# Paired score rows in a top-32 search, gate logits computed transposed, and operands of the second token cell mixed into the sums of the first

### What does this kernel compute?

```python
scores = (q @ k.T) / sqrt(D)                       # 16 heads of 576 x 576
kth = np.partition(scores, -32, axis=-1)[..., -32:-31]
scores = np.where(scores >= kth, scores, -1e9)     # keep the 32 largest of each row
attn = np.exp(scores - max); attn /= attn.sum(-1) + 1e-9
x = attn @ v                                       # as [1152, 512]
h = x @ w_in;  x = (h * sigmoid(h)) @ w_out
logits = x @ w_gate                                # [1152, 8]
P = np.exp(logits - logits.max())
for _ in range(8):
    P /= P.sum(1, keepdims=True) + 1e-9
    P /= P.sum(0, keepdims=True) + 1e-9
    P *= N / E
for e in range(8):
    out += P[:, e:e+1] * (np.maximum(x @ w1[e], 0) @ w2[e])
```

### What was edited?

Each score row of 576 is folded into two halves of 288: DVE writes the larger of each pair to `upper`, and POOL writes the smaller to `lower`, as the pair's sum less the larger, in 32-bit integer arithmetic on the bits. DVE searches `upper` for its 32 largest (four searches, three removals, as before but on 288 columns) and `lower` for its 16 largest (two searches, one removal), and finds the 32nd largest of the row as the largest of 17 minima of one sorted entry from each list. Two small operations of DVE go to ACT. The gate's logits are computed transposed, with the gate padded to 32 columns as the weights and 384 tokens as the moving operand, behind the first up cell, and turned back by three transposes behind the second. For the second token cell the sums get a place of their own (`x_sums_1`), and most of its operands are mixed between the first cells' sums. The rounds of the plan are laid out anew over the first two half experts.

```diff
+LT = 384
+GROUPED = 32 * (N // LT)
+MERGED = TOPK // 2 + 1
+PAIRED = 24
+LEAST = 15 + PAIRED + MERGED - 2
+MINS = LEAST + 2
...
# PE
                 need(pe, s_copied, tile)
+                need(pe, folded, tile)
...
+            def logits_by_expert():
+                pe.wait_ge(gate_in, 16)
+                pe.wait_ge(acc_added, KD * QUARTERS)
+                for a in range(KD):
+                    for j in range(N // LT):
+                        last = pe.matmul(ps_gate[REST * j:REST * (j + 1), 0:LT],
+                                         gate_raw[:, a, :],
+                                         x2[:, a, LT * j:LT * (j + 1)], start=a == 0, stop=a == KD - 1)
+                last.then_inc(logits_t_done, 1)
+
+            def logits_by_token():
+                pe.wait_ge(logits_t_copied, 1)
+                for i in range(LT // P):
+                    last = pe.transpose(ps_gate[:, GROUPED * i:GROUPED * (i + 1)],
+                                        logits_t[0:GROUPED, P * i:P * (i + 1)], ident[0:GROUPED, 0:GROUPED])
+                last.then_inc(logits_done, 1)
...
             def expert_up(he, cell):
-                if isinstance(he, int) and he == 0 and cell % 2 == 0:
-                    pe.wait_ge(xo_lo_done, PRODUCTS * (cell // 2 + 1))
# in product(), for each product i of the first half expert's cells 0 and 2
+                if isinstance(he, int) and he == 0 and f == 0:
+                    pe.wait_ge(xo_lo_done, PRODUCTS * c + X_ORDER[c].index(i) + 1)
...
-            pe.wait_ge(gate_in, 16)
-            pe.wait_ge(acc_added, KD * QUARTERS)
-            for t in range(TT):
-                last = logits_of(t)
-            last.then_inc(logits_done, 1)
-
             for cell in range(len(CELLS)):
                 expert_up(0, cell)
-                if cell >= 2:
-                    column_sums(cell - 2)
+                if cell == 0:
+                    logits_by_expert()
+                if cell == 1:
+                    logits_by_token()
...
# ACT
+            def scale_max(tile):
+                act.wait_ge(maxed, tile + 1)
+                act.mul(stats[:, tile % 2, 32:33], stats[:, tile % 2, 0:1], -(D ** -0.5)).then_inc(max_scaled, 1)
+
+            def guard_sum(tile):
+                st = stats[:, tile % 2, :]
+                act.wait_ge(exp_done, tile + 1)
+                act.activation(st[:, 36:37], st[:, 34:35], ACT.Identity, bias=guard[:, :]).then_inc(guarded, 1)
...
             w1_high(0, PRODUCTS - 1)
-            act.wait_ge(acc_added, KD * QUARTERS)
-            for place in range(2, PRODUCTS):
-                x_high(1, place)
-            act.wait_ge(xo_lo_done, 2 * PRODUCTS)
...
# DVE
+            def fold(tile):
+                dve.wait_ge(s_copied, tile + 1)
+                need(dve, lower_ready, tile - 1)
+                dve.tensor_tensor(upper[:, tile % 2, :], ps_s[:, 0, 0:KHALF], scores[:, tile % 3, KHALF:S],
+                                  ALU.max).then_inc(folded, 1)
+
             def search(tile, k):
...
                 dve.max(stats[:, tile % 2, 8 * k:8 * k + 8],
-                        scores[:, tile % 3, :] if k == 0 else rest[:, tile % 2, :]).then_inc(maxed if k == 0 else topped, 1)
+                        (upper if k == 0 else upper_left)[:, tile % 2, :]).then_inc(maxed if k == 0 else topped, 1)
...
+            def search_lower(tile, k):
...
+                dve.max(stats[:, tile % 2, LEAST - 8 * k:LEAST - 8 * k - 8:-1], lower[:, tile % 2, :]).then_inc(lower_topped, 1)
+
+            def remove_lower(tile):
+                dve.wait_ge(lower_topped, 2 * tile + 1)
+                dve.match_replace(lower[:, tile % 2, :], stats[:, tile % 2, LEAST - 7:LEAST + 1], lower[:, tile % 2, :],
                                   LOWEST).then_inc(dropped, 1)
+            def merge(tile):
...
+                pairs = st[:, 15:15 + 2 * PAIRED].rearrange("p (i j) -> p j i", i=2)[:, 0:MERGED, :]
+                dve.tensor_reduce(st[:, MINS:MINS + MERGED], pairs, AX.X, ALU.min).then_inc(merged, 1)
+
+            def least_kept(tile):
...
-                dve.tensor_scalar(st[:, 32:33], st[:, 0:1], -(D ** -0.5), None, ALU.mult)
-                dve.tensor_scalar(st[:, 33:34], st[:, TOPK - 1:TOPK], PENALTY, None, ALU.mult).then_inc(kth_ready, 1)
+                dve.tensor_scalar(st[:, MINS:MINS + MERGED], st[:, MINS:MINS + MERGED], PENALTY, None, ALU.mult, ALU.max,
+                                  accum_out=st[:, 33:34]).then_inc(kth_ready, 1)
...
             for step in STEPS:
                 if old:
                     search(step - 1, 2)
-                if 0 <= step - 3 < ALL:
-                    guard_sum(step - 3)
                 if new:
                     search(step, 0)
                 take_slice(slice_at(step - 1, 1))
...
                 if old:
                     remove(step - 1, 2)
+                    search_lower(step - 1, 0)
                 if new:
                     remove(step, 0)
                 if old:
                     search(step - 1, 3)
+                    remove_lower(step - 1)
                 if new:
                     search(step, 1)
                 if old:
-                    least_kept(step - 1)
+                    search_lower(step - 1, 1)
                 if new:
                     remove(step, 1)
+                if old:
+                    merge(step - 1)
+                if step + 1 < ALL:
+                    fold(step + 1)
+                if old:
+                    least_kept(step - 1)
                 take_slice(slice_at(step, 0))
...
+            cell_sums(0, 0)
+            x_sums(1, 2)
+            x_sums(1, 3)
+            x_low(1, 3)
+            x_low(1, 4)
+            cell_sums(0, 1)
+            x_low(1, 5)
+            x_low(1, 6)
             dve.wait_ge(logits_done, 1)
...
# POOL
+            def sum_pairs(tile):
+                pool.wait_ge(s_copied, tile + 1)
+                need(pool, lower_topped, 2 * (tile - 1))
+                pool.tensor_tensor(lower[:, tile % 2, :].bitcast(I32), scores[:, tile % 3, 0:KHALF].bitcast(I32),
+                                   scores[:, tile % 3, KHALF:S].bitcast(I32), ALU.add).then_inc(pair_summed, 1)
+
+            def take_upper(tile):
+                pool.wait_ge(pair_summed, tile + 1)
+                pool.wait_ge(folded, tile + 1)
+                pool.tensor_tensor(lower[:, tile % 2, :].bitcast(I32), lower[:, tile % 2, :].bitcast(I32),
+                                   upper[:, tile % 2, :].bitcast(I32), ALU.subtract).then_inc(lower_ready, 1)
...
             for step in STEPS:
                 if 0 <= step - 2 < ALL:
                     lower_scores(step - 2)
+                if step < ALL:
+                    sum_pairs(step)
+                    take_upper(step)
                 if step <= ALL:
                     split_pieces(pieces_at(step - 1, 0))
```

More of the change, by code:

```diff
@@ L18 @@
 F32R = mybir.dt.float32r
+I32 = mybir.dt.int32
 ALU = mybir.AluOpType
@@ L66 @@
 U2, U3, H22, H21, H12, P1 = range(6)
-X_ORDER = (0, 4, 6, 3, 1, 2, 5)
+X_ORDER = ((0, 4, 6, 3, 1, 2, 5), (0, 4, 3, 1, 2, 5, 6))
 X_SUMS = (3, 1, 2, 5)
@@ L88 @@
 KROWS = 96
+MERGED = TOPK // 2 + 1
+HIGHEST = 3.4028234663852886e38
+PAIRED = 24
+LEAST = 15 + PAIRED + MERGED - 2
+MINS = LEAST + 2
 PENALTY = 2.0 ** 94
@@ L239, in build @@
         ones = sb("ones", [P, 1])
-        stats = sb("stats", [P, 2, 37])
-        gate_raw = sb("gate_raw", [P, KD, E])
+        stats = sb("stats", [P, 2, MINS + MERGED])
+        guard = sb("guard", [P, 1])
+        gate_raw = sb("gate_raw", [P, KD, REST])
         plan = sb("plan", [P, TT, E])
@@ L250, in build @@
         plan_e = sb("plan_e", [P, TT])
+        logits_t = sb("logits_t", [P, LT])
         early = ExitStack()
@@ L260, in build @@
         scores = sb("scores", [P, 3, S], F32, early)
-        rest = sb("rest", [P, 2, S], F32, early)
+        upper = sb("upper", [P, 2, KHALF], F32, early)
+        upper_left = sb("upper_left", [P, 2, KHALF], F32, early)
         probs = sb("probs", [P, 2, KC * P], F32, early)
@@ L269, in build @@
         g_f32 = sb("g_f32", [P, GSLOTS, QT], F32, early)
+        lower = sb("lower", [P, 2, KHALF], F32, early)
         early.close()
@@ L277, in build @@
         parts_f32 = sb("parts_f32", [P, 6, QT])
+        before_h = ExitStack()
+        x_sums_1 = sb("x_sums_1", [P, UF, N], F32, before_h)
+        before_h.close()
         h_hi = sb("h_hi", [P, UF, N], F32R)
@@ L288, in build @@
         ps_up, ps_down, ps_gate = banks[:, 0:4], banks[:, 4:7], banks[:, 7, :]
+        ps_logits = ps_gate[:, 0:GROUPED * LT // P].rearrange("p (i j x) -> p j i x", j=N // LT, x=REST)[:, :, :, 0:E]
+        ps_sums = ps_gate[:, LT:LT + E]
         XO, RO = P, QT
@@ L297, in build @@
         guarded, rinv_ready = sem("guarded"), sem("rinv_ready")
+        folded, pair_summed, lower_ready = sem("folded"), sem("pair_summed"), sem("lower_ready")
```

(132 more changed lines are left out.)

19 lines of the change are left out of this document (8 added, 11 removed).

### Where does the old version spend its time?

How to read it: one execution, slowest core, us unless ns; L and a number is a source line. 1 busy time by engine, 2 the same in 40 slices (tenths; PEclk the granted TensorE clock), 3 DMA queues, 4 the chain that set the end, 5 groups by cost and what they waited for, 6 DMA issues and landing times.

```text
span 1274.7 us, 24228 instructions
## 1 busy us (share of the span) xinstructions
PE 1233.4 (97%) x8520; PEld 1086.0 (85%) x8520; DVE 812.0 (64%) x1952; ACT 524.7 (41%) x1144; POOL 515.1 (40%) x433
## 2 busy tenths in 40 slices
PE   6999999999999999999999999999999999999998
PEld 5778787887887899898898998998998998998997
DVE  5999999999999426873643543543543543543543
ACT  4876666667667433312312412412412412412410
POOL 2765434435334345525235235235235325325310
PEclk9999999999999997999999999999999999999999
DMA  5874655636536550112011011021011011011001
GB/s 132 272 259 152 255 203 187 230 111 235 199 117 240 222 202 34 41 60 66 2 66 67 0 66 66 0 66 66 0 66 66 0 66 66 0 66 66 0 0 74
DMA packets 72933, 130.18 MB, mean 102 GB/s; under 512 B 42016, under 2 KB 42016, under 8 KB 63648
## 3 DMA queue, kind: packets, MB, share of 16 engines
q1 hardware_dynamic: 72864, 129.27, 28.9%
HBM read 110.12 MB, written 19.14 MB: 101 GB/s over the span
## 4 chain that ended last, share of the span: by engine, by line
PE 77%; DVE 17%; ACT 2%; SPq 1%; POOL 1%; issue 1%; DMA 1%; DVEq 0%; ACTq 0%
PE banks L458 24%; PE banks L460 23%; PE banks L459 23%; DVE stats L956 7%; DVE rest L967 6%; PE banks L526 2%; PE banks L493 1%; PE banks L502 1%; PE banks L604 1%; DVE g_f L1012 1%; PE banks L519 1%; DMA q_nat<-in_q_dram 1%; POOL g_lo L1250 1%; DVE parts_f L1106 1%; SPq L379 1%
## 5 line engine op out<-in xcount | busy, mean ns | idle before, releaser
L458 PE MATMUL banks<-xo_lo,w_hi 128*128 128x288 f32 x896 | 267.4, 298 | 4.6 <-DVE parts_f L1106 4.3
L459 PE MATMUL banks<-xo_hi,w_lo 128*128 128x288 f32 x896 | 265.5, 296 | 0.0
L460 PE MATMUL banks<-xo_hi,w_hi 128*128 128x288 f32 x896 | 264.8, 296 | 0.0
L1185 DVE SCALAR_TENSOR_TENSOR x<-banks,plan_e,x 128x512 f32<-128x512 f32 x126 | 94.6, 751 | 248.7 <-PE banks L460 248.7
L1265 POOL TENSOR_TENSOR w_lo<-wu_raw,w_hi 128x512 fp32r<-128x512 f32 x64 | 83.1, 1309 | 410.8 <-ACT w_hi L840 410.8
L458 PE MATMUL banks<-wd_lo,h_hi 128*128 128x512 f32 x576 | 227.2, 394 | 0.0
L460 PE MATMUL banks<-wd_hi,h_hi 128*128 128x512 f32 x576 | 227.0, 394 | 0.0
L459 PE MATMUL banks<-wd_hi,h_lo 128*128 128x512 f32 x576 | 227.0, 394 | 0.0
L1106 DVE TENSOR_TENSOR parts_f<-banks,parts_f 128x288 f32<-128x288 f32 x320 | 145.3, 456 | 74.3 <-PE banks L460 66.2
L904 ACT ACTIVATE h_hi<-parts_f 128x288 fp32r<-128x288 f32 x192 | 85.2, 446 | 244.7 <-DVE parts_f L1106 244.7
L458 PEld LDWEIGHTS banks<-xo_lo,w_hi 128*128 128x128 f32 x896 | 169.2, 189 | 7.0 <-DVE parts_f L1106 3.4
(11 more groups left out here) (108 smaller groups left out, 2250.5 us busy)
## 6 DMA issues: line engine op xcount, KB each, us to landing
wu_raw<-in_moe_w_dram SPq DMA_DIRECT2D x32, 512.0 KB, 3.9
wd_raw<-in_moe_w_dram SPq DMA_DIRECT2D x32, 512.0 KB, 4.0
wu_hi<-kept_up_hi SPq DMA_DIRECT2D x14, 1024.0 KB, 6.1
wu_lo<-kept_up_lo SPq DMA_DIRECT2D x14, 1024.0 KB, 8.5
wd_hi<-kept_down_hi SPq DMA_DIRECT2D x14, 1024.0 KB, 6.2
wd_lo<-kept_down_lo SPq DMA_DIRECT2D x14, 1024.0 KB, 8.3
q_nat<-in_q_dram SPq DMA_DIRECT2D x64, 72.0 KB, 2.2
wu_raw<-in_moe_w_in_dram SPq DMA_DIRECT2D x8, 512.0 KB, 5.2
```

What stands on the lines that cost most here:

```text
L458: pe.matmul(to, a_hi, b_lo, start=first, stop=False, skip_group_check=added)
L459: pe.matmul(to, a_lo, b_hi, start=False, stop=False, skip_group_check=added)
L460: return pe.matmul(to, a_hi, b_hi, start=False, stop=last, skip_group_check=added)
L1185: dve.scalar_tensor_tensor(y_acc[:, t, :], bank, plan_e[:, t:t + 1], y_acc[:, t, :], ALU.mult, ALU.add).then_inc(y_added, 1)
```

### How fast was the old version?

| what | value |
|---|---|
| median of 3 runs | 1276.93 us (1276.65 to 1278.38) |
| the profiled execution's own time | 1276.48 us |
| its span | 1274.7 us |
| PE busy | 1233.4 us (97%) |
| DVE busy | 812.0 us (64%) |
| ACT busy | 524.7 us (41%) |
| POOL busy | 515.1 us (40%) |
| chain that ended last, by engine | PE 77%, DVE 17%, ACT 2%, the rest 4% |
| the MAX8 searches that read `rest` | x216, 156.5 us busy, mean 753 ns |
| the MATCH_REPLACE8 that read `rest` | x144, 107.2 us busy, mean 744 ns |
| the POOL subtraction behind the penalty, 128x576 | x72, 102.4 us busy, mean 1422 ns |

### Faster or slower?

The kernel now needs 1.3% less time.

The changed kernel takes 1259.64 us (median of 4 runs, 1258.5 to 1260.95), and the kernel before, measured beside it, 1276.79 us. The ratio is 0.9866, with a 95% interval of 0.9848 to 0.9884: about 17 us faster. The profiled execution took 1258.54 us, its span is 1256.7 us, 18.0 us shorter than before.

The account below looks back on a forecast made before the run. The prediction took VectorE's search to set the attention's pace, TensorE close behind and GpSimd filled in the first quarter. Savings of 13 + 1 + 8 = 22 us gave 1255 us, range 1238 to 1268.

Parts of the forecast that it names:

- its three terms: Savings forecast: 13 us in 54 later attention steps, 1 us in the first quarter, 8 us between up and expert stages.
- the expert loop as unchanged: Expert stage: the loop was taken as unchanged, with no saving in the sum.
- forecast 14 us: Attention: 13 us from 54 steps at 0.25 us each, plus 1 us in all in the first quarter.
- the 0.55 us that the prediction said: Attention search on VectorE (DVE): some 0.55 us saved of a step of about 5.5, 40 us over 72 steps if nothing else bound.
- 0.25 us, 13 us in all: Attention after the first quarter: 54 steps save 0.25 us each, as TensorE is busy 47.5 of 50 us, part only latency.
- the first quarter: Attention's first quarter: two added GpSimd (POOL) instructions, 1.45 us a step, fill that engine; 1 us saved in all.
- forecast 8 us: Between up and expert stages: cheaper logits and some 2 us of clock regained, less 2.5 us of new waits, save 8 us.
- not 5: Logits between up and expert stages: twelve matmuls of 384 columns, two passes each, take about 5 us instead of 13.5.
- 2.5 us of new waits for the second tokens' operands: Between up and expert stages: operands mixed into the cell sums cost 2.5 us of new waits.
- The way to slower: Attention: GpSimd's integer instructions at twice the price, 2.9 us a step, lose 25 us against 22: 1280 us; slower 0.06.
- the 0.71 us of the forecast: Attention on GpSimd (POOL): each added 288-wide instruction was priced at half the lowering subtraction's 1.42 us.

### Why the total was right and its terms were not

The prediction said 1255 us, 22 us less; measured were 1259.64, 17 less. The direction and the range (1238 to 1268) held, but the largest cause stood in none of its three terms, which were 13 us and 1 us in the attention and 8 us between the feed-forward and the experts; these gave 3.0, 0.2 and 5. That the total fell into the range was luck: with the gain that nobody had forecast taken away by 64 bytes of padding, the changed kernel took 1270.18 us.

**The main cause: where two operands lie.** The prediction took the expert loop as unchanged, since its instructions are. It gave more than half of the gain. Tensors that the change enlarges or adds moved h, the stationary operand of the experts' down product, by 2240 bytes a partition, to a distance from the moving operand (the down weights) that is a multiple of 512 bytes. A tile of 12 passes fell from 2.80 to 2.72 us, the down phase of a half expert (nine tiles) from 30.75 to 30.07 us, 16 of them 10.9 us. Shown both ways: padding alone, with no instruction changed, brought the kernel before from 1277.44 to 1266.84 us; and 64 bytes of padding took the changed kernel to 1270.18 us, a ratio of only 0.9955 (0.9938 to 0.9972) to the kernel before. So all that the change does by design is worth about 6 us, and the move some 11. The step that failed is the sentence that the expert loop is unchanged: its instructions are, but not their addresses.

**The attention (forecast 14 us, measured 3.2).** The price of an instruction was right: 0.36 to 0.37 us for 288 columns in place of 0.66. Counted from start to start, DVE's instructions fell from 5.6 to 5.1 us a step (the attention of one tile; mean of tiles 20 to 67), close to the 0.55 us that the prediction said. The term that was mis-sized is what a step gains from that in the last three quarters of the attention, put at 0.25 us, 13 us in all: 3.0 us came, because PE was at the pace there too, busy 47.5 of 50 us before and 48.2 after. With one of three passes of the first feed-forward left out in these quarters, in both kernels, the new search saved 16.5 us over the same tiles. I had seen PE's load and taken some of it for latency that could give way; it gave way by a quarter of what I said. For the first quarter the forecast was right: two more instructions on POOL fill it (29.58 of 30 us busy), and what DVE gains there is lost. With these two cut to 8 columns the quarter took 90.9 us in place of 96.1.

**Between the feed-forward and the experts (forecast 8 us, measured 5).** The gain up to the first expert product was larger than forecast, some 10 to 12 us (11.9 in the two profiled executions): the logits take 2.78 us and not 5, and the clock no longer falls there (1.00 in place of 0.69 from 480 to 500 us). But the first two half experts lost 6.9 us, not counting the 1.3 us that the move of h gave them: their down phases took some 10 us longer, and their up products (four cells each) some 3 less. The forecast had 2.5 us of new waits for the second tokens' operands; the loss had another reason. POOL splits the first half expert's down weights behind its maximum over the logits. The splits now ended 2.5 us later and PE came to them 16.5 us earlier, so that PE stood still for 3.9 us; it ran its next seven passes at a granted clock of 0.50, 1.4 us more. With the splits ahead of the maximum that down phase took 33.36 us in place of 38.81, and the kernel 1253.19 (one run). A further 2.9 us went on waits for the rounds that normalise the gate's plan, which now stand between down tiles; the mixed-in operands themselves cost little (0.8 us of waiting, for a copy on ACT).

**The way to slower** that was named, integer instructions on POOL at twice their price, did not come about: they take 0.80 us each, against the 0.71 us of the forecast.

### What carries over to other kernels?

When a change moves the time of a stage whose instructions it does not touch, compare where the operands lie before looking for a story in the schedule; padding by itself is the test, in both kernels. An engine that is 98% busy is worth relieving only by as much as the next one leaves: here two were level, and lightening one gave a fifth of its saving until the other was lightened too. And when one engine gets ahead while a result comes later, look at what stands behind that result's consumer in the consumer's queue.

### What did the runs show of the hardware that was not expected?

The time of the down product's passes, with the granted clock at 1.00 and PE busy all the time, depended on where the stationary operand begins relative to the moving one. In float32r passes of 128x128 weights and 512 columns, a tile of 12 took:

| kernel | h's distance from the down weights, modulo 512 bytes | one tile, us | down phase, us |
|---|---|---|---|
| after | 0 | 2.72 | 30.07 |
| before, h moved by 192 | 0 | 2.72 | 30.07 |
| after, both moved by 64 | 0 | 2.72 | 30.08 |
| before, h moved by 64 | 384 | 2.79 | 30.65 |
| before | 320 | 2.80 | 30.75 |
| after, h moved by 64 | 64 | 2.80 | 30.76 |

That is 0.08 us of 2.80, 3%. These four distances do not tell a multiple of 512 from one of 256. Why it is so was not shown; that the reading of the next weights and the reading of the moving columns disturb each other is one possibility. The Trainium skill, "TensorE: Matmul & The Clock Gate", section "Step-by-step: what each phase is for", says that TensorE has two independent read ports, so that loading the next weights does not take read bandwidth from the running matmul. If that were all, padding could not change the pace; here it did, and the measurement decides. "SBUF — State Buffer", section "Operand start alignment", also of the Trainium skill, asks only that an operand begin at a multiple of its element size and says that its runs timed nothing; here every operand begins at such a multiple, and the time differs by 3% all the same.

The up product did not show this. Its three steps from cell to cell stayed at 16.83 to 16.84 us in half experts 3 to 14 of all these kernels. By the sizes in the kernel its token operands lie in blocks of 1152 bytes and its weights in blocks of 1024, so that within each cell the distance runs through 0, 128, 256 and 384 bytes modulo 512, and its passes of 288 columns start 0.13 us apart at each of them, 384 included, where the down product was slow. Distances such as 64 and 320 were not tried there.
